# One extra gather of row 0 by GpSimd ahead of the first expert's gathers, in a fused attention and MoE kernel

### What is the reference?

```python
# attention: B, H, S, D = 4, 8, 768, 48
for t in range(S):
    state = alpha[:, :, t, :, None] * state + np.einsum('bhd,bhe->bhde', k[:, :, t], v[:, :, t])
    y[:, :, t] = np.einsum('bhd,bhde->bhe', q[:, :, t], state)
x = y.transpose(0, 2, 1, 3).reshape(3072, 384)
# experts: w_gate 384x8, w1 8x384x1024, w2 8x1024x384, cap = 3072 // 8
flat = (x @ w_gate).flatten()
for idx in np.argsort(-flat):
    tok, e = idx // E, idx % E
    if assigned[tok] >= 0 or counts[e] >= cap:
        continue
    assigned[tok] = e
    counts[e] += 1
for e in range(E):
    x2[assigned == e] = np.maximum(x[assigned == e] @ w1[e], 0.0) @ w2[e]
# gated MLP: 384 -> 1536 -> 384
g = x2 @ w_gate2
out = (g * (1.0 / (1.0 + np.exp(-g))) * (x2 @ w_val)) @ w_out
```

### Which lines change?

GpSimd zeroes a new tile `row_zero` (128 partitions by one 32-bit word, allocated with the routing's tiles) at set-up. After the last rows of `x_rows` are stored and before the wait for the first list, it gathers row 0 of `x_rows` into all 128 partitions of `x_tok[:, 0, :]`, by an indirect DMA of the same shape as the three that follow, and waits for it to land. The first real gather overwrites these rows. The new tile shifts all tiles allocated after it, the experts' among them, by 32 bytes in each partition.

```diff
         self.judged = sem("judged")
+        self.warmed = sem("warmed")
         self.at = [0, 0]
+        self.row_zero = sb("row_zero", [P, 1], U32)
...
-    SET = 12 + FINE_ROUNDS
+    SET = 13 + FINE_ROUNDS
...
             pool.memset(ap[:], value).then_inc(self.ready, 1)
+        pool.memset(self.row_zero[:], 0).then_inc(self.ready, 1)
...
                 for r in range(2):
                     pool.wait_ge(stored[r], 16 * UNITS // 2)
+                pool.indirect_dma_start(
+                    out=x_tok[:, 0, :], out_offset=None, in_=x_rows,
+                    in_offset=bass.IndirectOffsetOnAxis(ap=quick.row_zero[:, 0:1], axis=0)).then_inc(quick.warmed, 16)
+                pool.wait_ge(quick.warmed, 16)
                 pool.wait_ge(quick.listed, 1)
                 for t in range(T3):
                     pool.indirect_dma_start(
```

### What did one profiled run look like?

The page is one execution under the profiler, slowest core; times in us unless marked ns, Lnnn a source line. Parts: engine busy times, 40 slices in busy tenths (PEclk is TensorE's granted clock), DMA queues, the critical chain, the costliest instruction groups (busy, mean ns, idle before and its releaser), DMA issues.

```text
span 847.7 us, 16569 instructions
## 1 busy us (share of the span) xinstructions
PE 819.5 (97%) x6116; PEld 783.7 (92%) x6116; DVE 508.6 (60%) x1095; ACT 299.5 (35%) x607; POOL 236.1 (28%) x263
## 2 busy tenths in 40 slices
PE   9999993899999999999999999999999999999995
PEld 5889883699999999999999999999999999999995
DVE  9999986846554655465546554665466546642332
ACT  2566652432343224323332333233323332333221
POOL 4222210388613041304130414050405040504001
PEclk9999996899999999999999999999999999999998
DMA  8898852402300230023002300230023002300000
GB/s 294 282 323 290 285 173 73 161 1 75 103 19 9 74 102 19 9 74 102 19 9 74 102 19 9 74 102 19 9 74 102 19 9 74 102 18 11 1 1 32
DMA packets 25858, 70.98 MB, mean 84 GB/s; under 512 B 3808, under 2 KB 10464, under 8 KB 25824
## 3 DMA queue, kind: packets, MB, share of 16 engines
q1 hardware_dynamic: 19296, 56.39, 20.2%
q0 software_dynamic: 3072, 9.44, 3.3%
q10 hardware_dynamic: 3456, 4.72, 1.5%
HBM read 61.10 MB, written 9.44 MB: 83 GB/s over the span
## 4 chain that ended last, share of the span: by engine, by line
PE 81%; DVE 2%; issue 1%; DMA 0%; POOL 0%; POOLq 0%; ACT 0%; ACTq 0%
PE ps_up L1778 48%; PE ps_acc L1778 30%; PE ps_turn_again L1002 1%; PE ps_turn_again L1023 1%; PE ps_turn L1784 1%; PE ps_turn_again L840 0%; DVE quick_at_row L922 0%; DMA x_tok<-x_rows,slot_token 0%; DVE quick_at_row L809 0%; PE ps_up L1784 0%; POOL x_tok L1615 0%; POOLq L1911 0%; DVE quick_base L822 0%; PE ps_turn_again L844 0%; DVE quick_fills L816 0%
## 5 line engine op out<-in xcount | busy, mean ns | idle before, releaser
L1778 PE MATMUL ps_up<-z_high,gated_high 128*128 128x384 f32 x576 | 197.8, 343 | 0.0
L1778 PE MATMUL ps_up<-z_high,gated_low 128*128 128x384 f32 x576 | 194.6, 338 | 0.0
L1778 PE MATMUL ps_up<-z_low,gated_high 128*128 128x384 f32 x576 | 193.6, 336 | 0.0
L1560 POOL TENSOR_TENSOR w_low<-w_raw,w_high 128x384 fp32r<-128x384 f32 x120 | 118.6, 1014 | 248.3 <-ACT w_high L1641 248.0
L1778 PEld LDWEIGHTS ps_up<-z_high,gated_high 128*128 128x128 f32 x576 | 108.3, 188 | 0.0
L1778 PEld LDWEIGHTS ps_up<-z_low,gated_high 128*128 128x128 f32 x576 | 108.1, 188 | 0.2
L1778 PEld LDWEIGHTS ps_up<-z_high,gated_low 128*128 128x128 f32 x576 | 108.3, 188 | 0.0
L1725 DVE TENSOR_TENSOR act_out<-ps_up,act_out 128x384 f32<-128x384 f32 x96 | 53.4, 557 | 89.8 <-ACT act_out L1657 88.1
L1660 ACT CAST u_high<-ps_up 128x384 fp32r<-128x384 f32 x96 | 46.1, 480 | 169.3 <-DVE ps_up L1729 169.3
L1657 ACT ACTIVATE act_out<-ps_up 128x384 f32<-128x384 f32 x96 | 47.2, 492 | 142.0 <-PE ps_up L1778 141.9
L1778 PE MATMUL ps_acc<-gated_high,u_high 128*128 128x384 f32 x288 | 97.4, 338 | 0.0
(11 more groups left out here) (220 smaller groups left out, 1420.9 us busy)
## 6 DMA issues: line engine op xcount, KB each, us to landing
w_raw<-in_experts SPq DMA_DIRECT2D x64, 384.0 KB, 3.0
qka_in<-in_qka SPq DMA_DIRECT2D x22, 770.5 KB, 5.8
gated_raw<-in_gated SPq DMA_DIRECT2D x12, 576.0 KB, 5.7
v_in<-in_v SPq DMA_DIRECT2D x24, 192.0 KB, 5.0
x_rows<-y_rows ACTq DMA_DIRECT2D x24, 192.0 KB, 3.7
qka_in<-in_qka SPq DMA_DIRECT2D x2, 512.0 KB, 5.1
qka_in<-in_qka SPq DMA_DIRECT2D x2, 258.5 KB, 3.8
out<-o_tok,to_rows POOLq DMA_INDIRECT x24
```

Of the source, the lines that this page charges most:

```text
L1560: part = pool.tensor_tensor(w.low[:, m % RING, cols], w.raw[:, m % RING, cols], w.high[:, m % RING, cols].bitcast(F32), ALU.subtract)
L1778: mm = pe.matmul(acc, lhs[a], rhs[b], start=(first and i == 0), stop=(last and i == 2))
```

### How fast was the old version?

| what | us |
|---|---|
| median of 3 runs | 849.14 (849.04 to 849.73) |
| the profiled execution's own time | 849.57 |
| its span in the trace | 847.7 |
| TensorE matmuls busy | 819.5 (97% of the span) |
| VectorE busy | 508.6 (60%) |
| ScalarE busy | 299.5 (35%) |
| GpSimd busy | 236.1 (28%) |

### Faster or slower?

The edit hardly moved the run time (-0.46%).

The changed kernel takes 845.60 us (845.25 to 845.94, 5 runs) against 849.42 us (849.04 to 849.73, 5 runs) for the kernel before: ratio 0.9954, 95% interval 0.9943 to 0.9966. It is 3.8 us faster, where 0.45 us was forecast. Three single executions in the whole record (2060.78 us of the kernel before, 1623.59 and 3888.93 us of the last two experiments) took about two to five times as long as the rest and stand outside the ranges given here.

A forecast was written before the change was run, and what follows sets the result against it. The prediction took the gathers to bound the start and TensorE the rest; of 1.25 us saved in the gathers 0.45 would come through, the shift adding zero: 849.14 to about 848.7 us, range 847.0 to 850.3.

The forecast's parts named there:

- the shift by 32 bytes: Every operand of the experts moves; columns and matmuls stay the same, so zero effect, the main uncertainty in both directions.
- mirror image: Experts' reads and writes of shifted tiles gain some half a per cent over 688 us: 845.5 us.
- slower case: TensorE's or VectorE's reads and writes of shifted tiles lose some half a per cent over 688 us: near 852.5 us.
- Where the path lies: From routing's end through gathers to the first product at 160.21 us; then TensorE bounds, and any earlier start is kept.
- The price of first use: Excess of the first two GpSimd gathers over the third, paid by an earlier gather: 0.99 + 0.26 = 1.25 us.
- The cap on the gain of the gather: Before the first expert, TensorE's constant matmuls until 158.06 us and ScalarE's casts let through 0.45 of 1.25 us.
- The memset and the row reads: Set-up memset hidden in GpSimd's idle time; 128 row reads share DMA queues with weight loads that have slack.

The follow-up runs named there:

- the last two experiments: Against the kernel before: only z and u moved by 32 bytes, 848.93 us; then 64 bytes of padding ahead of the experts' tiles, 849.77 us.
- the fast kernels: The changed kernel, 845.60 us; its new tile without the extra gather, 845.71; the kernel before with two 32-byte paddings, all operands at multiples of 64, 845.72.

### Why the prediction missed

**Main cause.** The kernel became 3.8 us faster (849.42 to 845.60 us) because the new 4-byte tile, which takes 32 bytes in each partition, moved the experts' tiles by 32 bytes, so that they and the older tile `gated_high`, the high parts of the gate and value weights, start at the same place modulo 64 bytes (and modulo 256). With the new tile alone and no extra gather the kernel took 845.71 us; with the gather alone and nothing moved, 849.46. Padding that put `gated_high` at a multiple of 64 and the experts' tiles 32 above one took 849.43; padding that put all of them at multiples of 64 took 845.72. It is the place of `gated_high` relative to the other operands that counts, not the address of any of them. Which one it has to agree with is not fully shown: `gated_low`, the other weight tile of the same products, or z, which streams past both, or both of these. With only z and u moved, so that z agreed with `gated_high` but not with `gated_low`, the kernel took 848.93 us beside 849.44, so agreement with z alone brings about 0.5 us, with an interval that reaches zero. The gain sits in the gate and value products, whose step of 18 fell from 3.16 to 3.12 us, 96 times: added up over the trace, from 306.4 to 302.9 us.

**What failed: the shift by 32 bytes was put at zero.** The prediction said that no row shows a cost by address. There was a row: in the chain of waits before, 9 products into `ps_acc` took 1.56 us and 18 of the same shape into `ps_up` 3.16 us, where twice 1.56 is 3.12. The excess of 0.04 us at each of 96 steps is the gain. The prediction's own mirror image of its slower case, half a per cent of the experts' 688 us off for 845.5 us (845.7 by its own numbers), came near the measured time by luck: it was the half per cent of the other side with its sign turned, for all reads and writes alike, and lay outside the forecast range. The gain comes from one relation among tiles and shows nearly all in one kind of product.

**Where the path lies: right, for the experts.** TensorE bounds them: from the first to the last start of a product they became 3.7 us shorter, and the time fell by 3.8. That an earlier start is kept in full is not shown: with the extra gather and the new tile the first product started at 159.67 us, with the tile alone at 160.43, yet the spans of these two executions are 843.6 and 843.9 us.

**The price of first use: only half right.** It was taken from three gathers of 1.94, 1.21 and 0.95 us, with 1.25 us to be saved. In the changed kernel the first took 0.96 and the others 1.51 and 1.43: 0.20 us off the sum. There the second and the first 0.6 us of the third run while VectorE makes the low parts of the weights (four subtractions, 152.43 to 155.99 us); before, the third began at 156.45, after these ended at 156.2. That they hinder each other is a guess, not tested, and it does not fit every gather: the first of the changed kernel, from 152.31 to 153.27, lay beside them too and took only 0.96, and the second of the kernel before lay beside them from start to end and took 1.21, not 1.51. The Trainium skill, "SBUF — State Buffer", section "Who interferes with whom", has a VectorE instruction with two SBUF inputs contend with a GpSimd instruction that reads SBUF; by that rule the two longer gathers fit, the other two less well, and no run here took the overlap away.

**The cap on the gain of the gather: right in kind for the gather alone, not for the changed kernel.** The forecast let through 0.45 us, because TensorE's constant matmuls end late. With the gather alone TensorE had all rows before it was free: the constant matmuls took 7.17 us in that execution and held it until 158.37, and the third product then waited for VectorE, at 160.75 us against 160.66 in the kernel before. In time nothing was left, 849.46 against 849.43 us. In the changed kernel the first product did start 0.54 us earlier; 0.20 of it stems from an earlier end of the routing. What held it there was the last gather: its rows were forecast for 158.25 us, but it landed 3.55 us after its start instead of 3.04, at 158.94, and TensorE stood idle for 1.11 us until then. The constant matmuls were out of the way, because in that execution the granted clock had risen sooner (mean 0.56 of full speed from 150 to 155 us, against 0.50 in the kernel before, where it stood at 1.2 GHz), with constant matmuls of 6.05 us instead of 6.87. With or without the gather the kernels with agreeing operands take 845.60 and 845.71 us, which lie within each other's runs.

**The memset and the row reads: right.** Neither shows in any time.

### What carries over to other kernels?

When products of one shape run back to back at unequal distances (here 175.6 against 173.3 ns), compare the starts of all their operands, the high and the low weight tile and the moving ones, and pad until they agree. In the fast kernels here they agree modulo 256 bytes; whether 64 is enough was not tried. 32 bytes gave this kernel 0.45%. When a change adds or drops a small tile, everything allocated after it moves, so time the padding alone before crediting the instruction that came with it. A first instruction that is slower than its later twins isn't proof of a price of first use that an earlier one pays in full: here the first gather became 0.99 us shorter and the two behind it together 0.78 us longer.

### What did the runs show that was not expected?

- The start of operands changes the rate of fp32r products of 384 columns: 175.8 ns from start to start when `gated_high` starts 32 bytes off the other operands modulo 64, 173.5 when all agree, at a granted clock of full speed in both. The loss is a fixed pattern over the steps, which returns in each expert, not noise: in the kernel before, each of the eight experts has a mean between 175.7 and 175.8 ns. In the timeline of the kernel before, each weight load starts together with the matmul ahead of it and lasts 0.19 us, longer than the 0.18 us until the next:

```profile
190.19 0.34 PE L1778 MATMUL ps_up<-z_high,gated_low 128*128 128x384 f32 x1
190.19 0.19 PEld L1778 LDWEIGHTS ps_up<-z_low,gated_high 128*128 128x128 f32 x1
190.37 0.19 PEld L1778 LDWEIGHTS ps_up<-z_high,gated_high 128*128 128x128 f32 x1
```

  So by the trace a moving operand and the next stationary one are read from SBUF at the same time. That the two reads disturb one another is a guess, and so is a cost of two successive weight loads with different starts; only the dependence on the starts is shown. The Trainium skill, "SBUF — State Buffer", section "Who interferes with whom", gives TensorE two independent read ports, one for the moving operand and one for the weight load. From ports that are wholly independent no dependence on the start of the moving operand relative to the weights would be expected. With z and u alone moved by 32 bytes the mean distance went from 175.8 to 175.2 ns, but the time only from 849.44 to 848.93 us, within its interval, so no run here settles whether the two ports disturb each other.
- The project products, with `gated_high` and `gated_low` moving and u stationary, have operands 32 bytes apart in the kernel before too, and hardly show it: 174.0 ns from start to start, as against 173.5 with agreeing starts.
